# Two fused MLPs behind a local attention: first tile's second MLP brought forward, activations kept in PSUM, weight low parts on GpSimd

## What was changed

- In the first six halves of the list, the second MLP of the first tile starts directly behind its first MLP (third half, where it was the fourth). At the end of the second half (`drain`) TensorE finishes the last four blocks' way down and turns three products; ScalarE and VectorE make the second MLP's input in the order tail, main, tail's parts.
- In three halves (`direct`) the first MLP's curve is made by a clamp of VectorE from PSUM and one Square of ScalarE with scale and bias (before: Relu, clamp, Square), and the activation is written back to its PSUM bank. A bank is then free for the next block once the low part is made (act_lo_ready, before act_ready).
- All 32 low parts of the weights, and two small ones for the first block, are made by GpSimd instead of VectorE; it starts behind the last product of the first tile.
- The product turns of the second tile, and the attention of the second to fourth tiles, lie in other places of VectorE's and TensorE's order; softmax and mixing steps have counters of their own.
- The third tile's 24 block moves are issued half by SyncE and half by ScalarE (`moves`).

```diff
+                self.mid_sums, self.last_products, self.drain = mid_sums, last_products, drain
+                self.direct, self.c0, self.moves = direct and kind == FIRST, 0, moves
+
+            def act(self, q):
+
+                return hidden[q % 4] if self.direct else act_full[q % 2]
...
-            Half(FIRST, Tile(0, 0), 0, 0, sums=SECOND, new_weights=True,
-                 attention=attend(TILE1, SOFTMAX[2:], (0, 0, 0, 0)) + attend(TILE1, PRODUCTS, range(1, 8)),
-                 turn=TILE1, turn_products=tuple(zip((4, 5, 6, 7), PRODUCTS)),
-                 splits=((0, 1, 2), (1, 1, 3), (3, 2, 0), (4, 2, 1), (5, 2, 2), (6, 2, 3), (7, 3, 0))),
-            Half(FIRST, Tile(0, 0), 1, HC, sums=SECOND, new_weights=True,
-                 turn=TILE1, turn_at=(3, 4), turn_products=tuple(zip((0, 1, 2), PRODUCTS[4:])),
-                 attention=attend(TILE2, SOFTMAX, (2, 3, 6, 6, 7, 7), exp=5),
-                 splits=((0, 3, 1), (1, 3, 2), (2, 3, 3), (4, 4, 0), (5, 4, 1), (6, 4, 2), (7, 4, 3))),
-            Half(FIRST, TILE1, 0, 2 * HC, mid=Tile(0, 0), mid_sums=SECOND,
-                 attention=attend(TILE2, MIXING[0:2], (6, 7)),
-                 splits=((0, 5, 0), (1, 5, 1), (3, 5, 2), (7, 5, 3))),
-            Half(SECOND, Tile(0, 0), 0, 3 * HC, new_weights=True,
-                 attention=attend(TILE2, MIXING[2:10], range(8)),
-                 splits=tuple((q, 6 + q // PARTS, q % PARTS) for q in range(2 * PARTS))),
-            Half(FIRST, TILE1, 1, 4 * HC, flip=TILE2, flip_at=2,
-                 attention=attend(TILE2, MIXING[10:], (0, 1, 2)) + attend(TILE3, SOFTMAX, (3, 4, 6, 6, 7, 7), exp=5)),
-            Half(SECOND, Tile(0, 0), 1, 5 * HC, new_weights=True, mid=TILE1, turn=TILE2, turn_at=(2, 3),
-                 attention=attend(TILE3, MIXING[:2], (0, 1))),
+            Half(FIRST, Tile(0, 0), 0, 0, direct=True, sums=SECOND, new_weights=True,
+                 turn=TILE1, turn_products=((7, PRODUCTS[0]),),
+                 attention=attend(TILE1, SOFTMAX, (1, 2, 4, 4, 5, 5), exp=3) + attend(TILE1, PRODUCTS[:2], (6, 7)),
+                 splits=((0, 1, 2), (1, 1, 3), (2, 2, 0), (3, 2, 1), (5, 2, 2), (6, 2, 3), (7, 3, 0))),
+            Half(FIRST, Tile(0, 0), 1, HC, direct=True, sums=SECOND, new_weights=True, drain=True,
+                 turn=TILE1, turn_products=((0, PRODUCTS[1]), (3, PRODUCTS[2])), last_products=PRODUCTS[3:6],
+                 attention=attend(TILE1, PRODUCTS[2:6], (1, 2, 4, 5)),
+                 splits=((0, 3, 1), (1, 3, 2), (2, 3, 3), (3, 4, 0), (4, 4, 1), (5, 4, 2), (6, 4, 3))),
+            Half(SECOND, Tile(0, 0), 0, 2 * HC, new_weights=True,
+                 turn=TILE1, turn_at=(3, 4), turn_products=((2, PRODUCTS[6]),),
+                 attention=attend(TILE1, PRODUCTS[6:], (0,)) + attend(TILE2, SOFTMAX, (1, 1, 3, 3, 3, 3), exp=2)
+                 + attend(TILE2, MIXING[:4], (4, 5, 6, 7)),
+                 splits=((0, 5, 0), (0, 5, 1), (1, 5, 2), (2, 5, 3))),
+            Half(FIRST, TILE1, 0, 3 * HC, direct=True,
+                 attention=attend(TILE2, MIXING[4:9], (0, 2, 4, 5, 7)),
+                 splits=((0, 6, 0), (1, 6, 1), (2, 6, 2), (3, 6, 3), (4, 7, 0), (5, 7, 1), (6, 7, 2), (7, 7, 3))),
+            Half(FIRST, TILE1, 1, 4 * HC, flip=TILE2, flip_at=5,
+                 attention=attend(TILE2, MIXING[9:], (0, 2, 3, 4)) + attend(TILE3, SOFTMAX[:2], (6, 7))),
+            Half(SECOND, Tile(0, 0), 1, 5 * HC, new_weights=True, mid=TILE1, turn=TILE2, turn_at=(5, 6),
+                 moves=((0, 0, 4), (1, 4, 8), (2, 8, 12)),
+                 attention=attend(TILE3, SOFTMAX[2:], (1, 1, 2, 2), exp=0) + attend(TILE3, MIXING[:2], (3, 4))),
...
+            queue.wait_ge(blocks_ready, s - 1)
+            blocks = result[:, :, :].rearrange("p j (e r) -> p j e r", r=Q)
+            main = in_lo[FIRST][b][:, :].bitcast(FP32).rearrange("p (j a r) -> p j a r", j=J, r=Q)
+            tail = raw_tail.rearrange("p (j a r) -> p j a r", j=J, r=Q)
+            for e, a in itertools.islice(itertools.product(range(D // Q), range(P // Q)), first, end):
+                target, at = (main, e * Q) if e < P // Q else (tail, e * Q - P)
+                queue.dma_start(target[at:at + Q, :, a, :],
+                                blocks[a * Q:(a + 1) * Q, :, e, :]).then_inc(blocks_loaded, 16)
...
-                    move_blocks(s + 2, s % 2)
+                    move_blocks(sp, s + 2, s % 2, first=MOVED if s == 0 else 0)
...
+            pool.wait_ge(mix_step, mixes_before(1))
+            for at, (lo, raw, hi) in enumerate(((up_lo, raw_up, up_hi), (up_tail_lo, raw_up_tail, up_tail_hi))):
+                pool.wait_ge(weights_hi, at + 1)
+                nc.gpsimd.tensor_tensor(lo[0][:, 0:P], raw[0][:, 0:P], hi[0][:, 0:P].bitcast(FP32),
+                                        ALU.subtract).then_inc(first_lo, 1)
+            for piece in range(2 * PIECES):
+                m, c, i = piece // PIECES, piece % PIECES, piece % 2
+                skip = P if piece == 0 else 0
+                cols, chunks = slice(c * PF + skip, (c + 1) * PF), slice(c * PC, (c + 1) * PC)
+                for part, (lo, raw, hi) in enumerate((
+                    (up_lo[m][:, cols], raw_up[i][:, skip:PF], up_hi[m][:, cols]),
+                    (up_tail_lo[m][:, cols], raw_up_tail[i][:, skip:PF], up_tail_hi[m][:, cols]),
+                    (down_lo[m][:, chunks, :], raw_down[i][:, :, 0:P], down_hi[m][:, chunks, :]),
+                    (down_tail[m][:, chunks, TAIL:P], raw_down[i][:, :, P:D], down_tail[m][:, chunks, 0:TAIL]),
+                )):
+                    pool.wait_ge(weights_hi, piece * PARTS + part + 1)
+                    nc.gpsimd.tensor_tensor(lo, raw, hi.bitcast(FP32), ALU.subtract).then_inc(weights_lo, 1)
...
-                    pe.wait_ge(mid_ready, ph.s + 1)
+                    pe.wait_ge(mid_hi_ready, ph.s + 1)
                 if n >= 4:
-                    pe.wait_ge(act_ready, n - 3)
+                    pe.wait_ge(act_lo_ready if (ph if q >= 4 else before).direct else act_ready, n - 3)
...
+                    if ph.h == 0 and q == 0 and m == SECOND and k in (2, 3):
+                        pe.wait_ge((mid_lo_ready, mid_ready)[k - 2], ph.s + 1)
...
-                    up(ph, q)
+                    up(ph, q, before)
                     if q >= LAG:
                         down(ph, q - LAG)
-                    elif before is not None:
+                    elif before is not None and not before.drain:
                         down(before, HC - LAG + q)
                     for slot, step in ph.turn_products:
                         if slot == q:
                             turn_product(ph.turn.s, step)
+                if ph.drain:
+                    for q in range(HC - LAG, HC):
+                        down(ph, q)
+                    for step in ph.last_products:
+                        turn_product(TILE1.s, step)
...
+                    for slot, first, stop in ph.moves:
+                        if slot == q:
+                            move_blocks(act, ph.turn.s, ph.turn.parity, first, stop)
+                if ph.drain:
+                    hi(ph, HC - 1)
+                    for step in MID_ORDER:
+                        mid(ph.s, ph.parity, step, ph.sums, ph.n0 + HC)
...
-            soften(1)
...
+                nc.vector.tensor_tensor(act_lo[q % 4][:, :], ph.act(q)[:, :], act_hi[q % 4][:, :].bitcast(FP32),
                                         ALU.subtract).then_inc(act_lo_ready, 1)
+
+            def extra(ph, q):
+
+                for tile, steps, _ in ph.attention:
+                    for step, slot in steps:
+                        if slot == q and step < SOFTMAX_STEPS:
+                            softmax_step(tile, step)
+                        elif slot == q:
+                            mixing_step(tile, step)
+                if ph.flip is not None and q == ph.flip_at:
+                    flip(ph.flip.s)
 
             def run(ph, before):
                 for q in range(HC):
                     n, c, h = ph.n0 + q, curve[q % 2], hidden[q % 4]
-                    dve.wait_ge(curve_ready, n + 1)
-                    if ph.kind == FIRST:
-                        nc.vector.tensor_scalar_min(c[:, :], c[:, :], 1.0).then_inc(clamp_ready, 1)
-                    if ph.kind == SECOND:
-                        dve.wait_ge(act_lo_ready, n - 1)
-                        nc.vector.tensor_tensor(act_full[q % 2][:, :], h[:, :], c[:, :],
-                                                ALU.subtract).then_inc(act_ready, 1)
-
-                    for tile, steps, _ in ph.attention:
-                        for step, slot in steps:
-                            if slot == q:
-                                attention_step(tile, step)
-                    if ph.flip is not None and q == ph.flip_at:
-                        flip(ph.flip.s)
+                    if ph.direct:
+
+                        dve.wait_ge(hidden_ready, n + 1)
```

(147 more changed lines are left out.)

49 lines of the change are left out of this document (15 added, 34 removed).

## The program it belongs to

```python
x = attention(x, weight_gen)        # K = 7 taps, zeros ahead of the sequence; softmax over the taps (+1e-9)
h = x @ moe_w_in                    # 192 -> 2048
g = np.where(h >= 1, h, np.where(h <= -1, 0.0, (h + 1) ** 2 / 4))
x = g @ moe_w_out                   # 2048 -> 192
h = x @ moe2_w_in
out = (h - np.tanh(h)) @ moe2_w_out
```

## Baseline

| | before |
|---|---|
| time, median of 3 | 1207.15 us (1206.6 to 1207.58) |
| the profiled execution's own time | 1206.13 us |
| its span in the profile | 1204.3 us |
| TensorE matmuls busy | 1188.3 us (99%) |
| VectorE busy | 1042.4 us (87%) |
| ScalarE busy | 791.8 us (66%) |
| GpSimd busy | 3.0 us, 9 instructions |

### One profiled run, no edit

The page is one execution under the profiler, slowest core; times in us unless marked ns, Lnnn a source line. Parts: engine busy times, 40 slices in busy tenths (PEclk is TensorE's granted clock), DMA queues, the critical chain, the costliest instruction groups (busy, mean ns, idle before and its releaser), DMA issues.

```text
span 1204.3 us, 15887 instructions
## 1 busy us (share of the span) xinstructions
PE 1188.3 (99%) x5266; PEld 978.9 (81%) x5266; DVE 1042.4 (87%) x1747; ACT 791.8 (66%) x1427; POOL 3.0 (0%) x9
## 2 busy tenths in 40 slices
PE   8989999999999999999999999999999999999998
PEld 7868888788888888888888888888888888888877
DVE  8999898897989989898898988979899898977765
ACT  5876666666666666667666666666666666667654
POOL 1000000000000000000000000000000000000000
PEclk9999999999999999999999999999999999999999
DMA  7320102011010101101011020110101010000001
GB/s 219 111 62 9 42 14 50 8 18 39 14 50 13 43 8 19 46 15 50 3 20 42 14 51 9 18 38 16 49 14 47 4 20 8 14 14 6 8 1 27
DMA packets 112422, 37.74 MB, mean 31 GB/s; under 512 B 101338, under 2 KB 107990, under 8 KB 112340
## 3 DMA queue, kind: packets, MB, share of 16 engines
q1 hardware_dynamic: 112196, 36.54, 12.7%
q10 hardware_dynamic: 144, 0.20, 0.0%
HBM read 24.89 MB, written 6.29 MB: 26 GB/s over the span
## 4 chain that ended last, share of the span: by engine, by line
DVE 59%; PE 20%; ACT 14%; issue 6%; DMA 0%; ACTq 0%; DVEq 0%
DVE act_lo L794 16%; DVE act_full L805 11%; PE hidden L426 10%; DVE act_full L822 9%; ACT act_hi L598 7%; DVE mixed L713 5%; DVE product L708 5%; DVE curve L802 4%; ACT curve L617 3%; PE sum_main L460 2%; PE sum_tail L461 2%; PE sum_tail L458 2%; PE sum_main L456 2%; PE sum_main L457 2%; ACT curve L610 1%
## 5 line engine op out<-in xcount | busy, mean ns | idle before, releaser
L598 ACT ACTIVATE act_hi<-act_full 128x512 fp32r<-128x512 f32 x512 | 323.2, 632 | 353.2 <-DVE act_full L805 246.1
L794 DVE TENSOR_TENSOR act_lo<-act_full,act_hi 128x512 fp32r<-128x512 f32 x512 | 349.6, 687 | 116.8 <-ACT act_hi L598 112.9
L426 PE MATMUL hidden<-in_hi,up_hi 128*128 128x512 f32 x512 | 201.0, 393 | 8.3 <-issue 4.7
L460 PE MATMUL sum_main<-act_lo,down_hi 128*128 128x512 f32 x511 | 200.7, 393 | 2.4 <-DVE act_lo L794 1.3
L426 PE MATMUL hidden<-in_tail,up_tail_hi 128*128 128x512 f32 x512 | 199.9, 390 | 0.2 <-DVE in_tail L733 0.2
L426 PE MATMUL hidden<-in_lo,up_hi 128*128 128x512 f32 x512 | 199.9, 390 | 0.0
L426 PE MATMUL hidden<-in_hi,up_lo 128*128 128x512 f32 x512 | 199.8, 390 | 0.0
L426 PE MATMUL hidden<-in_tail,up_tail_lo 128*128 128x512 f32 x512 | 199.6, 390 | 0.0
L456 PE MATMUL sum_main<-act_hi,down_hi 128*128 128x512 f32 x511 | 199.3, 390 | 0.0
L458 PE MATMUL sum_tail<-act_hi,down_tail 128*128 128x512 f32 x511 | 199.3, 390 | 0.0
L457 PE MATMUL sum_main<-act_hi,down_lo 128*128 128x512 f32 x511 | 199.3, 390 | 0.0
(11 more groups left out here) (97 smaller groups left out, 1049.8 us busy)
## 6 DMA issues: line engine op xcount, KB each, us to landing
x_win<-in_x SPq DMA_DIRECT2D x14, 960.0 KB
out<-raw_up SPq DMA_DIRECT2D x360, 16.0 KB, 1.5
in_lo<-result SPq DMA_DIRECT2D x224, 16.0 KB, 1.8
raw_down<-in_moe_w_out SPq DMA_DIRECT2D x8, 384.0 KB, 4.4
raw_up<-in_moe_w_in SPq DMA_DIRECT2D x8, 256.0 KB, 3.2
raw_up_tail<-in_moe_w_in SPq DMA_DIRECT2D x16, 128.0 KB, 4.0
logits<-in_weight_gen SPq DMA_DIRECT2D x16, 112.0 KB, 2.2
end_main<-result SPq DMA_DIRECT2D x112, 16.0 KB, 1.8
```

The costliest lines, as they stand in the source:

```text
L426: last = nc.tensor.matmul(bank[:, :], w[m][:, c * P:(c + 1) * P], v[m][b][:, :], start=k == 0, stop=k == 4)
L460: nc.tensor.matmul(main[:, :], down_hi[m][:, c, :], lo[:, :], start=False, stop=final)
L598: nc.scalar.activation(act_hi[q % 4][:, :], act_full[q % 2][:, :], ACT.Copy).then_inc(act_hi_ready, 1)
L794: nc.vector.tensor_tensor(act_lo[q % 4][:, :], act_full[q % 2][:, :], act_hi[q % 4][:, :].bitcast(FP32), ALU.subtract).then_inc(act_lo_rea ...
```

## Measured

Slower: a run takes 4.9% more time than it did.

| | before | after |
|---|---|---|
| time, median | 1206.88 us | 1266.31 us |
| ratio to the kernel before | | 1.0491, 95% interval 1.0478 to 1.0503 |
| span of the profiled execution | 1204.3 us | 1263.2 us |
| TensorE, VectorE, ScalarE, GpSimd busy | 99%, 87%, 66%, 0% | 96%, 83%, 62%, 3% |
| matmuls in the row from 150 to 1100 us | 4164 | 3969 |

The kernel became 59.4 us slower.

What follows compares the result with a forecast made beforehand. TensorE was taken to bound the kernel, so only its waits and slow time could be won: 1207.15 - 8.2 + 2.5 = 1201.4 us, rounded to 1201, 8 times in 10 between 1197.5 and 1205.5.

Steps and rivals of the forecast that it cites:

- the sum: Waits and slow clock to be won in the first 85 us: 0.93 + 1.14 + 6.1 = 8.2 us.
- Nearly all of that lies in the first 85 us: Time in which TensorE waits or runs slow, the only time to be won, lies nearly all there; VectorE is behind.
- 8.2 us of waits and slow clock in the first stage: First 85 us: waits of 0.93 and 1.14 us, and 6.1 us lost at clock 0.81, all to be won.
- about 1 us of wait: Left at the second MLP's start, which follows the first directly; three product turns fill the gap while its input is made.
- 1.5 us set aside for slower steps elsewhere: Added because an activation's bank is freed only behind its low part, and ScalarE issues twelve moves.
- GpSimd's speed, the prediction's main doubt: GpSimd must do about 2,800 columns of low parts between 11.8 and 19.6 us; at worst 2.8 us for 512.
- the 1.4 us that the prediction had as still in time: GpSimd's time for 512 columns that would still be in time for the fifth block, beginning at 19.6 us.
- The estimate of 1.1 us: GpSimd's time for 512 elements, estimated from the skill's 4497 ns for 2048; no run had shown it yet.
- its 1209 us by a slow GpSimd: Rival: fifth block waits until about 27 us, later weights late, some 10 us against 8.2 won; chance of slower 0.08.

## Looking back

### Why the prediction was wrong

**The main cause of the slowdown was not in the sum at all: the attention steps of VectorE were moved behind the low part of the activation, in the loop that every half of all 16 tiles runs through.** The swap alone, put into the kernel before, makes it 1259.81 us against 1207.37 us, 52.4 us more; undone in the changed kernel, in the halves that keep activations in SBUF, it brings 1266.31 us down to 1218.20 us, 48.1 us less. The low part needs ScalarE's high part, and that needs the activation that VectorE has just written. With the attention step in between (0.95 us) ScalarE's 0.63 us are hidden; without it VectorE stands still for 0.36 us in such a block of the first MLP, which then takes 2.86 us and not 2.41. TensorE needs 2.3 us a block. The blocks without attention steps take VectorE 2.1 us on average. That slack covers the short excess, as the kernel before keeps TensorE busy; it does not cover the long one: TensorE waits for activations, and its row from 150 to 1100 us has 3969 matmuls where it had 4164.

**"Nearly all of that lies in the first 85 us": the step that failed.** The prediction looked there for time to be won, and set aside 1.5 us for slower steps in all the rest. Little could indeed be won later, but 59.2 us could be lost, nearly all of it there, and were. The diff showed `lo` ahead of `extra` in the shared loop; the prediction does not name it and has no price for it. VectorE was 87% busy, a share that leaves little room for a wait in each block. A stretch with nothing to win still has something to lose.

**The 8.2 us of waits and slow clock in the first stage: gone as forecast, but as much came in their place.** The kernel before waited 0.93, 1.14 and 4.71 us and ran at a clock of 0.81 behind the last; in the changed kernel 0.37 us are left at 19 us, and the second MLP started without a wait and without the fall of the clock. The prediction left about 1 us of wait, at the start of the second MLP. With the three losses undone (attention step back in place, all block moves by SyncE, the third tile's input two slots earlier) the trace shows six waits of TensorE in other places, 8.3 us together, and the kernel is at 1207.15 us against 1206.90, ratio 0.9999: the first stage as a whole gave nothing. The longest wait, 2.91 us at 31 us, is TensorE waiting for the first attention product of the second tile, which stands at the end of the first half in both engines' orders. The next, 1.69 us at 104 us, is for a low part of an activation, behind which alone a bank kept in PSUM is freed, a slower step that the prediction had named; 1.26 and 1.34 us are for the low parts of the second and third tiles' inputs.

**The 1.5 us set aside for slower steps elsewhere, with the twelve moves in them: far too small even without the swap.** Two more parts of the change cost time behind the first 85 us. The twelve block moves issued by ScalarE cost 5.0 us (1266.31 us against 1261.32 us with all moves by SyncE): four moves hold its queue for 2.55 us, and it stands still for 2.03 us before the next tanh. The Trainium skill, DMA: Bandwidth & Descriptors, section "Rules for kernel authors", says that spreading DMAs over several queues adds no bandwidth and only saves the issuing engine's time. On the time the traces agree: half of the moves took SyncE 8.1 us to issue and all 24 took it 15.5 us, but SyncE had little else to do in the stretch (two loads), and the engine loaded instead, ScalarE, was on the path. On bandwidth no run here speaks. The third tile's input, made in slots 5 and 6 of its half instead of 2 and 3, cost another 6.2 us, by the run that makes it, its transpose and three attention steps earlier (1213.34 us against 1207.15 us): two waits of 2.59 and 2.75 us, with the granted clock at 0.74 over 20 us. Undone one after the other, the three account for 48.1 + 4.9 + 6.2 = 59.2 us of the 59.4 us that the kernel lost; the runs are of different rounds, between which the kernel before moved by 0.5 us.

**GpSimd's speed, the prediction's main doubt: nearly harmless.** Up to 20 us a low part of 512 columns took it 1.29 to 1.30 us, inside the 1.4 us that the prediction had as still in time; over all 22 of them the mean was 1.37 us. TensorE waited for weights 0.37 us at 19 us and 0.75 us at 66 us. The estimate of 1.1 us from the Trainium skill, GPSIMD Engine Reference, section "Performance versus the Vector engine", was 0.2 us short of the trace. The prediction gave the way to a slower kernel to the wrong part of the change: its 1209 us by a slow GpSimd came from the part that was new, while the loss came from a part that had only been moved.

### What to carry to other kernels

When a change to one stage touches a loop that all stages share, price the edit in the steady stretch first, times the number of passes: a wait of 0.36 us in blocks with an attention step was worth 48 us here, six times what the stage being tuned had to give. Between a result that another engine must turn round (high part) and the step that needs it back (low part), keep independent work; if VectorE has an odd piece to place, that gap is where it is free. And bringing a stage forward moved the waits to other consumers here (8.2 us taken away, 8.3 us new): list every input of the next stages with the slot in which it is made, before counting the gain.

### What the runs showed that I had not expected

**A clamp that reads PSUM takes 682 ns for 512 columns, one that reads SBUF 420 ns.** The groups of VectorE by form, 13 to 110 us of the kernel after:

```profile
L859 DVE TENSOR_SCALAR curve<-hidden 128x512 f32<-128x512 f32 x24 | 16.4, 682 | 1.0 <-PE hidden L462 0.8
...
L864 DVE TENSOR_SCALAR curve<-curve 128x512 f32<-128x512 f32 x4 | 1.7, 420 | 1.2 <-ACT curve L658 1.2
```

So dropping ScalarE's first pass costs VectorE 0.26 us a block, 24 x 0.26 = 6 us of the 20 us that it is relieved of. The Trainium skill, VectorE: DVE Perf Modes, section "Why PSUM operands drop a tier", gives the reason: the double rate for fp32 needs both SBUF read ports, and PSUM has one. The two times agree with it.

**GpSimd and VectorE get in each other's way, but little.** GpSimd's timeline of the kernel after shows the 256-column low part alone and beside a VectorE product with two SBUF inputs (30.34 to 31.29 us):

```profile
15.79 0.73 POOL L441 TENSOR_TENSOR down_tail<-raw_down,down_tail 128x256 fp32r<-128x256 f32 x1
...
30.70 1.17 POOL L441 TENSOR_TENSOR down_tail<-raw_down,down_tail 128x256 fp32r<-128x256 f32 x1 [1.12 <-ACT down_tail L586]
```

It takes 0.44 us longer; the two overlap for 0.59 us. The other way round, a softmax step of VectorE that takes 0.39 us elsewhere took 0.87 us when it began at 65.33 us, 0.63 us before a low part of GpSimd ended. That is roughly as the Trainium skill, SBUF — State Buffer, section "SBUF: two separate sides", has it: an instruction of VectorE with two SBUF inputs and one of GpSimd that reads SBUF shut each other out for the length of the instruction; by it the delays would be the whole overlaps, 0.59 and 0.63 us, and the traces show 0.44 and 0.48 us. In the changed kernel the low parts and results of activations that are kept in PSUM have one input there and took their usual 0.69 us. What the contention costs the kernel was not tried. Nor was what the activations in PSUM alone are worth.
